# Top-k attention, channel mixing and routed experts: the routing stage between attention and experts laid out anew

## What was changed

The keep flags and fresh experts are laid out as sequences by 12 transposes straight into PSUM, and VectorE's four operations read them there; a constant row `follow`, 0 for the first token and 1 for all others, takes the place of `ones` and of the memset. The fields of the table are made by GpSimd, in two halves, and TensorE waits for them. The first three experts' weights are sent for within SyncE's loop over the slots, after the last attention step. The first five gathers take their indices from `TAB` itself. `fill(2)`, `fill(1)` and `fill(5)` are added and `fill(4)` becomes `fill(3)`. The reduction and the reciprocal behind the exponential stand after the first scan.

```diff
--- before.py
+++ after.py
@@ -241,6 +241,9 @@
 TILE = 128
 ETILES = NT // TILE + E - 1
 WSLOTS = 3
+
+EXPERTS_AT = [NSTEPS + 2 + 2 * e for e in range(WSLOTS)]
+assert EXPERTS_AT[-1] < NSLOTS
 UNROLL = 5
 PAD = NT
 
@@ -249,7 +252,7 @@
 
 CONST_COLS = [("ident", 128), ("signs", 2), ("iota8", E), ("eidx", 1), ("bsel", 32), ("bselT", B), ("prior", 32),
               ("same", 32), ("below", 32), ("later", 1), ("once", 1), ("fills", NT // TILE), ("tiles", ETILES),
-              ("edges", ETILES + 1), ("lanes", TILE), ("tokens", B * CH), ("ones", S)]
+              ("edges", ETILES + 1), ("lanes", TILE), ("tokens", B * CH), ("follow", S)]
 CAT = {}
 _at = 0
 for _n, _c in CONST_COLS:
@@ -259,8 +262,8 @@
 FIRST_CONSTS = 512
 
 
-ROUTE = {"flags": 5, "centered": 6, "turned": 7, "experts": 14, "ranks": 16, "counts": 21, "places": 27, "lanes0": 36, "lanes1": 37,
-         "lanes2": 38, "lanes3": 39, "tables": 46, "list": 48}
+ROUTE = {"flags": 5, "centered": 6, "experts": 10, "ranks": 15, "counts": 20, "places": 26, "edges": 29, "lanes0": 32, "lanes1": 33,
+         "lanes2": 34, "lanes3": 35, "tables": 42, "list": 44}
 LANE_PARTS = 4
 
 
@@ -354,8 +357,9 @@
         EX = XRF[0:RC, B * CH * E:2 * B * CH * E].rearrange("p (i e) -> p i e", e=E)
         FK = XRF[0:RC, 384:384 + 2 * B * CH].rearrange("p (n i) -> p n i", n=2)
         SM = XRF[0:RC, 432:432 + 3 * B * CH].rearrange("p (n i) -> p n i", n=3)
-        FKT = XRF[0:B * CH, 512:512 + 2 * RC].rearrange("p (n x) -> p n x", n=2)
-        SQ = MIXBUF[0:B, 0:2 * S].rearrange("p (n s) -> p n s", n=2)
+
+        SEQ = [t[0:B, 0:2, 0:HS].rearrange("p h (c x) -> p h c x", x=RC) for t in (PS, PTR)]
+        KEEP = MIXBUF[0:B, 0:S]
         GN = MIXBUF[0:B, 2 * S:4 * S].rearrange("p (n s) -> p n s", n=2)
         ES = MIXBUF[0:B, 4 * S:5 * S]
         OH = MIXBUF[0:32, 5 * S:6 * S].rearrange("p (h s) -> p h s", h=2)
@@ -396,7 +400,7 @@
         dx_done, mt_done, mix_done, ksq_done, sig_done, x1_done = sem("dx_done"), sem("mt_done"), sem("mix_done"), sem("ksq_done"), sem("sig_done"), sem("x1_done")
         w_in = [sem(f"w_in{i}") for i in range(WSLOTS)]
         w_ready, init_out = sem("w_ready"), sem("init_out")
-        route, route_pe, ex_done, seq_in = sem("route"), sem("route_pe"), sem("ex_done"), sem("seq_in")
+        route, route_pe, ex_done, fields_done = sem("route"), sem("route_pe"), sem("ex_done"), sem("fields_done")
         gathered = [sem(f"gathered{u}") for u in range(UNROLL)]
         scattered = [sem(f"scattered{u}") for u in range(UNROLL)]
         rt_done, xt_done, xgt_ready, h_done = sem("rt_done"), sem("xt_done"), sem("xgt_ready"), sem("h_done")
@@ -465,6 +469,13 @@
                 wait(sp, job_out, j + 1)
                 sp.dma_start(x1_dram[S * b + RC * f:S * b + RC * (f + 1), :], XROW[0:RC, i % 2, :]).then_inc(row_stored[i % 2], 16)
 
+            def load_expert(e):
+                w = BIG[:, (e % WSLOTS) * WEXP:(e % WSLOTS + 1) * WEXP]
+                sp.dma_start(w[:, 0:DC * FF].rearrange("p (c f) -> p c f", c=DC),
+                             w1[e, :, :].rearrange("(c p) f -> p c f", p=128)).then_inc(w_in[e % WSLOTS], 16)
+                sp.dma_start(w[:, DC * FF:].rearrange("p (f d) -> p f d", f=FC),
+                             w2[e, :, :].rearrange("(f p) d -> p f d", p=128)).then_inc(w_in[e % WSLOTS], 16)
+
             for k in range(NSLOTS):
                 for g in range(PAIRS, B * PAIRS):
                     if OUT_AT[PLACE_OF["T", g - 2, 0]] == k:
@@ -475,23 +486,16 @@
                     for j in EVICT.get((k, place), []):
                         if JOBS[j][0] == "g":
                             store_rows(j)
-
-
-            def load_expert(e):
-                w = BIG[:, (e % WSLOTS) * WEXP:(e % WSLOTS + 1) * WEXP]
-                sp.dma_start(w[:, 0:DC * FF].rearrange("p (c f) -> p c f", c=DC),
-                             w1[e, :, :].rearrange("(c p) f -> p c f", p=128)).then_inc(w_in[e % WSLOTS], 16)
-                sp.dma_start(w[:, DC * FF:].rearrange("p (f d) -> p f d", f=FC),
-                             w2[e, :, :].rearrange("(f p) d -> p f d", p=128)).then_inc(w_in[e % WSLOTS], 16)
+                if k in EXPERTS_AT:
+                    sp.wait_ge(pv_done, NSTEPS)
+                    load_expert(EXPERTS_AT.index(k))
+
 
             def announce_expert(e):
                 sp.wait_ge(w_in[e % WSLOTS], 32 * (e // WSLOTS + 1))
                 sp.sem_inc(w_ready, 1)
 
 
-            sp.wait_ge(pv_done, NSTEPS)
-            for e in range(WSLOTS):
-                load_expert(e)
             for e in range(WSLOTS):
                 announce_expert(e)
             sp.wait_ge(route, ROUTE['tables'])
@@ -606,6 +610,17 @@
                 products(k, "B")
 
 
+
+            pool.wait_ge(route, ROUTE["edges"])
+            half = B * CH // 2
+            for n in range(2):
+                part = slice(n * half, (n + 1) * half)
+                nc.gpsimd.tensor_tensor(INT[:, part, :], GEP[:, part, 0:ETILES], GEP[:, part, 1:], ALU.subtract).then_inc(fields_done, 1)
+                pool.wait_ge(fields_done, 3 * n + 1)
+                for w, field in enumerate((const("tokens", RC), SM[:, 0, :])):
+                    nc.gpsimd.tensor_tensor(FLD[:, part, w * ETILES:(w + 1) * ETILES], INT[:, part, :],
+                                            field[:, part].unsqueeze(2).to_broadcast([RC, half, ETILES]), ALU.mult).then_inc(fields_done, 1)
+
             pool.wait_ge(route, ROUTE["list"])
             pool.wait_ge(init_out, 16)
             for f in row_stored:
@@ -628,7 +643,11 @@
                                              bounds_check=NT - 1, oob_is_err=False).then_inc(scattered[u], 16)
 
             for u in range(UNROLL):
-                gather(u, 0, u)
+                hold(pool, held["pool"])
+                nc.gpsimd.indirect_dma_start(XG[:, u, :], None, x1_dram[:, :],
+                                             bass.IndirectOffsetOnAxis(ap=TAB[:, u, 0:1], axis=0)).then_inc(gathered[u], 16)
+                nc.gpsimd.tensor_copy(RT[:, u, :], TAB[:, u, :]).then_inc(rt_done, 1)
+            wait(pool, rt_done, UNROLL)
             with pool.Fori(1, ETILES // UNROLL) as i:
                 for u in range(UNROLL):
                     scatter((i - 1) * UNROLL + u, i - 1, u)
@@ -774,9 +793,6 @@
 
             act.wait_ge(route, ROUTE["centered"])
             nc.scalar.activation(EX[:, :, :], EX[:, :, :], ACT.Exp).then_inc(ex_done, 1)
-            act.wait_ge(route, ROUTE["turned"])
-            for n in range(2):
-                act.dma_start(SQ[:, n, :], FKT[:, n, :]).then_inc(seq_in, 16)
 
 
             act.wait_ge(route, ROUTE["tables"])
@@ -800,6 +816,7 @@
 
                     wait(act, tile_done, t + 2)
                     wait(act, scattered[u], 16 * i)
+                    wait(act, rt_done, t + 1)
                     nc.scalar.activation(Y[:, u, :], PY[u % 3][:, :], ACT.Copy, scale=RT[:, u, 1:2].bitcast(f32)).then_inc(y_done, 1)
 
                 if isinstance(t, int):
@@ -903,24 +920,24 @@
 
             link(nc.vector.tensor_scalar(FK[:, 1, :], L[:, :, E], -2.0 ** -23, None, ALU.is_gt), "flags")
             link(nc.vector.tensor_tensor(EX[:, :, :], L[:, :, 0:E], over(MX[:, :], E), ALU.subtract), "centered")
+            def by_bank(ap):
+                return ap.rearrange("p (h x) -> p h x", h=2)
+
             dve.wait_ge(route_pe, 1)
-            link(nc.vector.tensor_copy(FKT[:, :, :], PTR[0:NTK, 0, 0:2 * RC].rearrange("p (n x) -> p n x", n=2)), "turned")
+            link(nc.vector.tensor_tensor(by_bank(KEEP), PTR[0:B, 0:2, 0:HS], by_bank(const("follow", B)), ALU.mult))
+            link(nc.vector.tensor_scalar(GN[:, 0, :], KEEP, -1.0, 1.0, ALU.mult, ALU.add))
+            link(nc.vector.scalar_tensor_tensor(by_bank(GN[:, 1, :]), PS[0:B, 0:2, 0:HS], float(E), by_bank(GN[:, 0, :]), ALU.add, ALU.mult))
+            link(nc.vector.tensor_tensor_scan(ES[:, :], KEEP, GN[:, 1, :], 0.0, ALU.mult, ALU.add), "experts")
 
             dve.wait_ge(ex_done, 1)
             link(nc.vector.tensor_reduce(SM[:, 0, :], EX[:, :, :], AX.X, ALU.add))
             link(nc.vector.tensor_scalar(SM[:, 0, :], SM[:, 0, :], 1e-9, None, ALU.add))
             link(nc.vector.reciprocal(SM[:, 1, :], SM[:, 0, :]))
 
-            dve.wait_ge(seq_in, 16 * 2)
-            link(nc.vector.memset(SQ[:, 1, 0:1], 0.0))
-            link(nc.vector.tensor_scalar(GN[:, 0, :], SQ[:, 1, :], -1.0, 1.0, ALU.mult, ALU.add))
-            link(nc.vector.scalar_tensor_tensor(GN[:, 1, :], SQ[:, 0, :], float(E), GN[:, 0, :], ALU.add, ALU.mult))
-            link(nc.vector.tensor_tensor_scan(ES[:, :], SQ[:, 1, :], GN[:, 1, :], 0.0, ALU.mult, ALU.add), "experts")
-
             dve.wait_ge(route_pe, 2)
             link(nc.vector.tensor_scalar(OH[:, :, :], PS[0:32, 0:2, 0:HS], const("eidx", 32), None, ALU.is_equal))
             OHF = OH[:, :, :].rearrange("p h s -> p (h s)")
```

(19 more changed lines are left out.)

## The computation

```python
# attention, B=4, H=8, S=576, D=64
scores = scale * (q @ k.T)
kth = np.partition(scores, -32, axis=-1)[..., -32:-31]
attn = softmax(np.where(scores >= kth, scores, -1e9))
x = (attn @ v) -> [B, S, 512]

# mixing, 512 -> 1024 -> 512
xk = mu_k * x + (1 - mu_k) * x_prev
xr = mu_r * x + (1 - mu_r) * x_prev
x = sigmoid(xr @ w_r) * (np.maximum(xk @ w_k, 0) ** 2 @ w_v)

# experts, E=8, 512 -> 1024 -> 512
logits = x @ w_gate
local_gate = sigmoid(x @ w_local)
for s in range(S):                      # for each batch b
    fresh_e = argmax(logits[b, s])
    e = fresh_e if s == 0 or local_gate[b, s] < 0.5 else prev_e
    prev_e = e
    out[b, s] = softmax(logits[b, s])[e] * (relu(x[b, s] @ w1[e]) @ w2[e])
```

## Baseline

| what | before |
|---|---|
| median of 3 runs | 1191.22 us (1189.13 to 1194.34) |
| the profiled execution | 1190.01 us, span 1188.1 us |
| TensorE (PE) busy | 1057.5 us, 89% |
| VectorE (DVE) busy | 799.8 us, 67% |
| ScalarE (ACT) busy | 544.5 us, 46% |
| GpSimd (POOL) busy | 438.1 us, 37% |
| mean granted TensorE clock | 0.935 |
| granted clock, 808 to 820 us | 0.50 |
| granted clock, 820 to 830 us | 0.50 |
| granted clock, 830 to 840 us | 0.76 |
| granted clock, 840 to 850 us | 0.58 |
| DMA share, 808 to 820 us | 0.99 |

### Its profile

The page is one execution under the profiler, slowest core; times in us unless marked ns, Lnnn a source line. Parts: engine busy times, 40 slices in busy tenths (PEclk is TensorE's granted clock), DMA queues, the critical chain, the costliest instruction groups (busy, mean ns, idle before and its releaser), DMA issues.

```text
span 1188.1 us, 24734 instructions
## 1 busy us (share of the span) xinstructions
PE 1057.5 (89%) x9522; PEld 894.3 (75%) x9523; DVE 799.8 (67%) x1649; ACT 544.5 (46%) x929; POOL 438.1 (37%) x555
## 2 busy tenths in 40 slices
PE   4368998988988989989979999993799999999996
PEld 2257997977877978879968999993677777777774
DVE  5789999988989999999999999303422121221211
ACT  2376666566567676676676666520011111111110
POOL 0135555445445455546465445530212111121111
PEclk8598999989999989989999999995799999999998
DMA  6830000210011040000000000008432623420110
GB/s 138 261 77 2 1 9 3 47 34 22 15 28 28 2 95 1 15 8 1 9 15 2 15 2 2 15 15 304 179 109 98 243 100 131 165 91 35 34 35 4
DMA packets 81744, 70.95 MB, mean 60 GB/s; under 512 B 61991, under 2 KB 61991, under 8 KB 81642
## 3 DMA queue, kind: packets, MB, share of 16 engines
q1 hardware_dynamic: 77586, 58.26, 15.7%
q0 software_dynamic: 4000, 11.28, 2.8%
q10 hardware_dynamic: 56, 0.02, 0.0%
HBM read 60.08 MB, written 11.27 MB: 60 GB/s over the span
## 4 chain that ended last, share of the span: by engine, by line
PE 74%; DVE 6%; issue 5%; ACT 4%; POOL 4%; SPq 4%; DMA 1%; ACTq 0%; POOLq 0%; DVEq 0%
PE PM L1115 17%; PE SIX L1220 13%; PE PM L1227 10%; PE PM L1112 10%; PE SIX L1067 6%; PE SIX L1038 5%; PE SIX L1053 5%; DVE TOP L848 2%; PE SIX L1227 2%; DVE BIG L857 2%; PE PM L1130 1%; POOL P L526 1%; SPq L443 1%; POOL XM L553 1%; POOL DX L543 1%
## 5 line engine op out<-in xcount | busy, mean ns | idle before, releaser
L848 DVE MAX8 TOP<-BIG 128x8 f32<-128x576 f32 x576 | 405.6, 743 | 39.7 <-ACT BIG L661 39.6
L857 DVE MATCH_REPLACE8 BIG<-TOP,BIG 128x576 f32<-128x576 f32 x432 | 316.5, 738 | 0.0
L526 POOL TENSOR_TENSOR P<-BIG,P 128x576 f32<-128x576 f32 x144 | 202.7, 1430 | 149.3 <-ACT P L650 149.0
L1115 PE MATMUL PM<-XM,WMIX 128*128 128x128 f32 (+3 forms) x1728 | 226.7, 288 | 13.5 <-POOL XM L553 7.1
L1115 PEld LDWEIGHTS PM<-XM,WMIX 128*128 128x128 f32 x1728 | 214.7, 196 | 17.7 <-issue 5.9
L987 DVE TENSOR_SCALAR WMIX<-SIX 128x512 f32<-128x512 f32 x22 | 15.2, 691 | 237.6 <-PE SIX L1220 237.6
L1112 PE MATMUL PM<-KSQ,WMIX 128*128 128x128 f32 (+3 forms) x1152 | 146.6, 283 | 0.5 <-ACT X1T L731 0.3
L1112 PEld LDWEIGHTS PM<-KSQ,WMIX 128*128 128x128 f32 x1152 | 139.4, 193 | 2.2 <-ACT X1T L731 0.5
L1227 PE MATMUL PM<-BIG,WMIX 128*128 x288 | 126.6, 592 | 0.0
L1067 PE MATMUL SIX<-BIG 128*64 128x65 f32 x2880 | 105.9, 231 | 13.1 <-ACT BIG L667 13.1
L650 ACT ACTIVATE P<-BIG,NB 128x576 f32<-128x576 f32 x144 | 103.2, 765 | 25.4 <-DVE NB L834 25.3
(11 more groups left out here) (126 smaller groups left out, 1107.1 us busy)
## 6 DMA issues: line engine op xcount, KB each, us to landing
BIG<-in_moe_w SPq DMA_DIRECT2D x16, 2048.0 KB, 13.3
x_rows<-XROW SPq DMA_DIRECT2D x24, 192.0 KB, 2.0
BIG<-in_k SPq DMA_DIRECT2D x32, 128.0 KB, 2.5
BIG<-in_q SPq DMA_DIRECT2D x32, 128.0 KB, 2.5
BIG<-in_v SPq DMA_DIRECT2D x32, 128.0 KB, 2.4
WMIX<-in_moe_w_k SPq DMA_DIRECT2D x1, 2048.0 KB, 8.8
WMIX<-in_moe_w_v SPq DMA_DIRECT2D x1, 2048.0 KB, 15.5
WMIX<-in_moe_w_r SPq DMA_DIRECT2D x1, 1024.0 KB, 10.9
```

Of the source, the lines that this page charges most:

```text
L526: nc.gpsimd.tensor_tensor(P[n % 2][:, t, :], SC[n % 3][:, t, :], P[n % 2][:, t, :], ALU.subtract).then_inc(sub_done, 1)
L848: nc.vector.max(TOP[:, n % 2, t, 8 * r:8 * r + 8], src[:, t, :]).then_inc(top, 1)
L857: nc.vector.match_replace(WK[:, t, :], TOP[:, n % 2, t, 8 * r:8 * r + 8], src[:, t, :], NEG).then_inc(top, 1)
L1115: last = nc.tensor.matmul(o, (wk if kind == "k" else wr)[:, c, f * 128:(f + 1) * 128], XM[:, at % 2, "kr".index(kind), c, 0:n], start=(c = ...
```

## Expected

Bound taken: a single chain of small dependent operations between last attention job and first expert tile. Gains 5.4 + 2.0 + 2.8 + 0.8 + 0.6 = 11.6 us, giving 1179.6 us, between 1174 and 1187.

## Measured

Run time went down by 0.61%.

| | before | after |
|---|---|---|
| median of 8 runs each | 1187.55 us (1182.78 to 1194.67) | 1180.48 us (1178.28 to 1187.12) |
| ratio, 95% interval | | 0.9939 [0.9915, 0.9963] |
| profiled execution, its span | 1190.01 us, 1188.1 us | 1187.12 us, 1185.3 us |

The kernel is 0.6% faster: 7.07 us by the medians, between 0.37 and 0.85% by the interval; whether it is more than half a per cent these runs leave open. The profiled execution of after is the slowest of its eight, for a reason that lies ahead of the change: its routing began 4.66 us later than that of before (812.40 against 807.74 us), and it was already 4.65 us behind at the row store issued at 742.37 us before and at 747.02 after, 25 us ahead of the first weight load.

The account below looks back on a forecast made before the run.

Parts of the forecast that it names:

- the first term: Ahead of routing's first scan: sequence DMA, issue, copy and memset go, ten more transposes and one product come; net gain 5.4 us.
- the reduction behind the exponential: In routing: moved to run while TensorE works, it was to cost nothing on the chain.
- the fields on GpSimd: After the comparison with the edges: three field operations leave VectorE, so TensorE starts the table matmuls about 2.0 us earlier.
- the second half comes in time: At the table matmuls: GpSimd, some 0.75 us per half-size operation, was to finish its second half without holding up TensorE.
- the fills at the end and the gather: Before the first tile: clock held, hidden layer 7.14 not 9.26 us, transposes 0.7 less; gather 0.2, free queues perhaps 0.4.
- the fills within routing: Earlier fills in routing: may raise the clock sooner, or stand up to 1.5 us in the way; gain counted 0.8 us.
- run the tiles without a break: Expert loop behind routing: TensorE never pauses, so every microsecond taken from routing's chain comes off the end.
- stores behind the weights: SyncE's queue: 12 MB of weights delay last row stores, ScalarE waits for a buffer; with low-clock fills 1198 us; slower 0.03.

## Review

### Why the prediction came out as it did

The forecast was 1179.6 us, 11.6 us less than before. The kernel took 1180.48 us (8 runs), but the gain was 7.07 us by the medians, and 7.46 us from routing's start on by the profiles. That the time itself was met to 0.88 us is luck: of the 11.6 us forecast 4.53 were missing, and 3.67 of them were made up by the kernel before, which ran at 1187.55 us beside it (8 runs) and not at the 1191.22 us (3 runs) that the forecast started from. The stages below are of one profiled execution for each kernel, counted from routing's first VectorE operation.

**The main cause.** Routing is one chain, and the 6.45 us that it waited for two small DMAs of keep flags and experts are off it: the scan behind them starts 6.10 us after routing's start instead of 12.05. That is 5.95 of the 8.46 us by which the first tile's hidden layer ends earlier. The wait was mostly for DMA queues full of the experts' weights. With the two DMAs put back and the experts' first weights still sent for early, they took 1.93 us and the scan started at 7.53 us; with transposes and the weights late it started at 6.09 us. Either way around the queue frees the chain by 4.5 us or more, and together they give no more than the transposes alone. That settles the start of the scan. In the whole time the kernel with the DMAs put back had a ratio of 0.9969 to before and the changed one 0.9939, but their intervals, 0.9944 to 0.9994 and 0.9915 to 0.9963, overlap. The other 2.51 of the 8.46 us are 0.70 between that scan and the comparison with the edges and 1.84 in the first hidden layer, less 0.04 in the table; 1.00 us is lost again in the expert loop.

**Nearly right: the first term, forecast 5.4 us, measured 5.95.** The mechanism held, DMAs against ten more transposes and one product. Two of its parts were too small, on opposite sides of the sum: the hand-over around the 6.45 us of the DMA took another 1.97 us and not 0.8 (from the end of the transposes to the first VectorE operation that both kernels share it was 8.42 us), and the transposes cost 1.60 us more (2.09 against 0.49) and not 1.1. That the reduction behind the exponential costs nothing in TensorE's shadow was right too: in after it ended 0.39 us before VectorE had its next input.

**Failed: the fields on GpSimd, forecast 2.0 us, measured 0.** The step that failed is "the second half comes in time". The count took GpSimd's speed from operations in attention and let both engines run at full speed beside each other. The first table matmul did begin earlier, 3.91 us after the start of the comparison instead of 5.31, so 1.40 us of the 2.0. But VectorE's four lanes went from 3.92 to 5.42 us in all and GpSimd's operations from 0.7 to between 1.28 and 1.40 us, both having two inputs in SBUF. GpSimd's last field ended 7.83 us after the start of the comparison, and TensorE stood idle for 1.23 us ahead of the second half of its matmuls. From the comparison to the last of them it took 11.71 us, before 11.67. With the fields put back on VectorE alone the lanes fell to 0.96 us each and the kernel took 1181.02 us, which can't be told from the changed one.

**Mis-sized: the fills at the end and the gather, forecast 2.8 + 0.2 + 0.4 us, measured 1.85** (0.01 up to the hidden layer and 1.84 in it). The mechanism was right: the hidden layer went from 9.26 to 7.41 us at a granted clock of 1.00, and without the five fills it took 10.24 at 0.71. Without the fills the way from the last table matmul to the end of that layer took 17.16 us, in the kernel before 17.21, so by these profiles the gain hangs on them. The gather was faster than forecast: without the fills its rows landed 5.08 us after the last table matmul, before 6.11, which is 1.03 us where 0.6 was counted. What it and the faster transposes gave was taken by the fills, which were counted as hidden. They took 6.83 us at a granted clock of 0.65 and ended 1.74 us after the time at which the rows had landed in the kernel without them.

**Met by luck: the fills within routing, forecast 0.8 us, measured 0.70.** In the four other kernels with these fills the way from the first scan to the comparison took 11.74 us (fields on VectorE), 12.01 (weights late), 12.68 (DMAs put back) and 11.80 (no fills at the end), against 11.98 before and 11.28 after, so that there they gave between 0.24 us and a loss of 0.70. The matmuls behind that scan went from 2.14 to 1.15 us, and part of it was lost where `fill(1)` stood in front of the next matmuls: these began 0.5 us after their scan had ended in after, 1.0 to 1.7 us in the other kernels with that fill and less than 0.1 in before. The forecast had 1.5 us as the worst, which one of the five passed.

**Not foreseen: 1.00 us given back in the expert loop.** The prediction had TensorE run the tiles without a break, so that what routing saves comes off the end whole. But all five kernels with the change need 328.42 to 328.52 us from the end of the first hidden layer on, the one before 327.45. The loop's four turns carry it: TensorE stops at each, for 1.89, 1.52, 1.52 and 1.52 us before and 1.87, 2.01, 1.79 and 1.78 after. The third turn in the chain before and then after, from the end of one tile's output to the next hidden layer:

```profile
1072.89 0.02 issue
...
1073.20 0.03 issue
...
1073.28 0.11 issue
...
1074.41 1.69 PE SIX L1220 x13
```

```profile
1069.56 0.02 issue
...
1069.95 0.12 issue
...
1070.12 0.20 issue
...
1071.35 1.69 PE SIX L1238 x13
```

That is 1.52 us before and 1.79 after. The chain turns over ScalarE's instructions there, and what the change adds to ScalarE's loop is a wait for `rt_done` ahead of each output. One more wait stands in the turn, worth 0.08 us, and the two pauses shown, at the loop's own line, grew from 0.03 and 0.11 to 0.12 and 0.20. No kernel had this wait taken out alone, so that it is the cause stays an inference.

**Not come: stores behind the weights.** The way to 1198 us was that the weights delay the last row stores and ScalarE then waits for a buffer. The stores did land later (median 3.7 instead of 2.2 us in the stretch with the loads), but the same stretch of mixing jobs up to routing's start (from 788.83 us before, from 793.48 after) took 18.91 and 18.92 us.

### What to carry to other kernels

When a small DMA stands in a chain, look first at what else its engines carry at that moment: here moving 12 MB of loads out of its way was worth 4.5 us on the chain, and removing the DMA 1.4 us more. Removing the DMA alone gave all of it too. Before moving work from VectorE to GpSimd, look at what VectorE runs beside it: here, where both read two SBUF operands, both slowed, and a move counted at 2.0 us gave nothing. A fill that holds the clock has to end when the data come, and it should be sized for the clock that it will itself get.

### What the runs showed of the hardware

- The granted clock changed between 0.50 and 1.00 inside routing, and it fell at a different point of the chain in each kernel: the second 24 table matmuls took 3.45, 3.74, 4.79 and 5.20 us in four kernels that issue them alike. A stretch of 12 us of one profile is thus uncertain by about a microsecond, more than most terms of this forecast.
- The DMA engines at a share of 1.05 did not slow TensorE: the first 24 table matmuls took 2.78 us at a clock of 1.00 in the kernel with late weights, and 2.83 us in after with idle queues.
- In after, 38 us of the mixing stage's end ran beside the weight loads at 346 GB/s with TensorE busy for 37.52 us at a granted clock of 1.00 (columns: PE busy, PEld, DVE, ACT, POOL, granted clock, DMA share, GB/s):

```profile
770.00:808.00 38.00, 37.52 (x360) 36.73 (x354) 0.20 (x1) 10.28 (x26) 13.60 (x23) 1.00 0.93 346
```
